# Delta-rule attention with two MoE layers on one core: heads split by parity, state products in 64 by 64 tiles, slot order remade

## The chip, the cores and the metric

One Trainium2 chip, one core. The metric is the device time of the whole program in microseconds, a median over runs of the same program; lower is better. TensorE (PE) multiplies, VectorE (DVE), ScalarE (ACT) and GpSimd (POOL) work elementwise, SyncE (SP) issues the transfers.

## What is computed

The reference is a recurrence over 768 tokens for 4 batches of 8 heads of width 48, then two MoE layers on its output:

```python
for t in range(S):
    y[:, :, t] = einsum('bhd,bhde->bhe', q[:, :, t], state)
    v_old = einsum('bhde,bhd->bhe', state, kt)
    state = state + bt * einsum('bhd,bhe->bhde', kt, vt - v_old)
x = y.transpose(0, 2, 1, 3).reshape(B * S, H * D)       # 3072 x 384
p = domain_probs / domain_probs.sum(-1)
x = sum over 4 experts e of p[:, e] * (relu(x @ w1[e]) @ w2[e])      # 384 -> 1024 -> 384
out = (sigmoid(x @ w_gate) * (x @ w_val)) @ w_out                    # 384 -> 1536 -> 384
```

Here k is divided by its length first.

## The kernel before

The program has three stages, one after the other: attention (with half of expert 0 woven in), the experts, the gated layer. The change lies in attention alone, in `delta_rule_attention`.

**Tiles.** The tokens are cut into 6 chunks of 128, the 32 heads into two groups of 16. A window is one chunk of one group, so there are 12 windows, w = 0 to 11, and windows w and w + 2 belong to the same heads. The state lies in `S[p]` (p = w % 2) as 8 pairs of heads: the even head of a pair in partitions 0 to 63, in columns [.., 0, :], the odd head in partitions 64 to 127, in columns [.., 1, :]; the other two corners stay zero. The heads' keys and queries, transposed, lie in `KQ[p]` in the same way (index 0 keys times beta, index 1 queries), 128 tokens wide. `A32` is the masked key by key product, `QK` the query by key product, `XTf` the inverse that solves the window's recurrence.

**Steps of a window.** Each step is written once per engine, in functions `lev` (the inverse), `rec` (the recurrence), `pre` (preparation) and `moe` (half of expert 0, on tokens of earlier windows). `lev`: l0 to l4 invert 32 by 32 blocks by doubling, in float16: TensorE multiplies at four places of the array, DVE masks and transposes (L640, L642), ACT copies; then blocks, quads (POOL L493 to L504), m32y, m32z, m64y, m64z join the blocks. `rec`, for o = 0 and 1, each with a bank of its own, `rbank[o]`:
- z (PE L838): the state's share for every token; DVE L662 then makes R = beta v - z, ACT copies it to `Rf`.
- u0 (PE L855), au_a and au_b (PE L828, helper `halves`: A by U, 4 heads each), R2 (DVE L667), u2 (PE L868), Uu (DVE L674).
- y: first part (PE L875) state by queries, all 128 rows and columns of the array, both heads of a pair at once; second part (PE L879) `Uu` by `QK`, accumulated on it. ACT copies it to `yhi`, DVE makes `ylo` (L679), SP stores them.
- s (PE L887): the window's addition to the state, and sum (DVE L686), which adds it to `S[p]`.

`pre`: square, lengths, norm (L694 to L709), unit (POOL L536), turn (transpose the keys, PE L895, ACT copy, DVE L716), product (PE L903, DVE L727 mask to `A32`, L731 to `Ah`), first (POOL L527, DVE L720), value (POOL L516), turn_q and product_q (the same for queries, DVE L738 to `QK`). `moe`: up (PE L950), relu (ACT L628), low (DVE L745), down (PE L959), weigh (DVE L752).

**Halves.** Before, `rec`'s o is a half: heads 0 to 7 of the window in `rbank[0]`, heads 8 to 15 in `rbank[1]`. z of one o is 4 pairs by 2 token halves, 8 matmuls of 96 columns with 128 rows and 64 columns of weights, so each pair's zero corners are multiplied too.

**Order.** The order of all steps is written out by hand in `slot` (L205 to L285): slot w runs the inverse and z of window w, the recurrence of window w - 1 (function `r`), the preparation of window w + 1 (function `n`) and `moe` of window w - 2. `run` calls the slots, then a tail. Every engine walks through the same list and does the steps that it has code for, in this order; between engines there are only semaphores (`wait_ge`, or `past`, which leaves out waits on nothing). So a step's place in the list sets its place in the queue of every engine that takes part in it.

The line of z before, as an example of a step:

```python
last = mm(out[qs, 2 * D * i:2 * D * (i + 1)], KQ[p][:, 4 * o + i, 0, qs],
          S[p][:, 4 * o + i, :, 0:D], start=True, stop=True)
```

Of the kernel before, what the change touches and what calls it, by code (L numbers as in the profile page):

```python
# [7 lines left out]
F32 = mybir.dt.float32  # L8
# [58 lines left out]
def delta_rule_attention(nc, q, k, v, beta, consts, places, x_hi, x_lo, ident, id_in, early, room, x_first, x_first_in):  # L67
# [9 lines left out]
    with ctx:  # L77
# [126 lines left out]
        def slot(w, p, lev, rec, pre, moe):  # L204
# [6 lines left out]

            def n(step, which=None):
                if has_next:
                    pre(step, w + 1, 1 - p, which)
# [15 lines left out]
            if w > 1:  # L230
                rec("sum", w - 2, p, 1)
# [14 lines left out]
            pre("turn_q", w, p, 0)  # L246
# [3 lines left out]
            r("au_b", 0)  # L250
            pre("turn_q", w, p, 1)
# [29 lines left out]
            n("first", 0)  # L281
            n("first", 1)
            down(m, 0, 2, 3)
            pre("product_q", w, p, 1)
            r("s", 1)  # L285

        def run(lev, rec, pre, moe):
# [16 lines left out]
            for o in range(2):  # L304
                rec("u2", NW - 1, 1, o)
            for o in range(2):
                rec("y", NW - 1, 1, o)
# [17 lines left out]
        def half(hf):  # L325
            return slice(HH * hf, HH * hf + HH)

# [27 lines left out]
        with nc.Block() as block:  # L355

            @block.sync
            def _(sp):
# [24 lines left out]
                def store_y(w, o):  # L383
                    tok = first_token(w, o)
                    sp.wait_ge(yh_done, 2 * w + o + 1)
                    sp.wait_ge(yl_done, 2 * w + o + 1)
                    for par in range(2):
                        for src, dst in ((yhi[o], x_hi), (ylo[o], x_lo)):
                            rows = dst.rearrange("(j two d) n -> two d j n", two=2, d=D)[par]
                            sp.dma_start(rows[:, :, tok:tok + P],  # L390
                                         src[DP * par:DP * par + D, :, :].bitcast(F32)).then_inc(y_out[o], 16)
# [70 lines left out]
            def _(pool):  # L462
# [22 lines left out]
                def lev(step, w, p, hf):  # L485
# [147 lines left out]
            def _(dve):  # L633
# [24 lines left out]
                def rec(step, w, p, o):  # L658
                    if step == "z":
                        dve.wait_ge(z_rdy, 2 * w + o + 1)  # L660
                        dve.wait_ge(vb_done, w + 1)
                        nc.vector.tensor_tensor(R[p][o][:, :, :], vb[:, half(o), :], thin(rbank[o]),  # L662
# [18 lines left out]
                    if step == "sum":  # L681
                        dve.wait_ge(ds_rdy, 2 * w + o + 1)
                        for i in range(2):
                            rows = slice(DP * i, DP * i + DP)
                            part = S[p][rows, four(o), i, 0:D]
                            last = nc.vector.tensor_tensor(part, part, rbank[o][rows, 0:4 * D]  # L686
                                                           .rearrange("p (h d) -> p h d", d=D), ALU.add)
                        last.then_inc(s_done, 1)

                def pre(step, w, p, which):  # L690
# [30 lines left out]
                    if step == "product":  # L721
# [3 lines left out]
                        past(dve, au_rdy, 2 * (w - 2) + which + 1)  # L725
# [33 lines left out]
            def _(pe):  # L759
# [64 lines left out]
                def halves(out, o, heads, stat, mov):  # L824

                    for h in heads:
                        for qs in (slice(0, DP), slice(DP, P)):
                            last = mm(thin(out)[qs, h, :], stat[:, HH * o + h, qs], mov[:, h, :], start=True, stop=True)  # L828
                    return last

                def rec(step, w, p, o):
                    out = rbank[o]
                    if step == "z":
                        past(pe, r2_done, 2 * (w - 1) + o + 1)
                        past(pe, s_done, 2 * (w - 2) + o + 1)
                        for i in range(4):
                            for qs in (slice(0, DP), slice(DP, P)):
                                last = mm(out[qs, 2 * D * i:2 * D * (i + 1)], KQ[p][:, 4 * o + i, 0, qs],  # L838
                                          S[p][:, 4 * o + i, :, 0:D], start=True, stop=True)
                        last.then_inc(z_rdy, 1)  # L840
                    if step == "u0":
# [7 lines left out]
                        pe.wait_ge(sp_done, 2 * w + o + 1)  # L849
                        if o == 0:  # L850
                            pe.wait_ge(fx_done, w + 1)
                        else:
                            pe.wait_ge(ft_done, w + 1)
                        for h in range(HH):
                            last = mm(thin(out)[:, h, :], XTf[:, HH * o + h, :], Rf[o][:, h, :],  # L855
                                      start=True, stop=True)
                        last.then_inc(u0_rdy, 1)
                    if step == "au_a":
                        pe.wait_ge(u0_done, 2 * w + o + 1)
                        halves(out, o, range(HH // 2), A32[p], U0[o])  # L860
                    if step == "au_b":
                        halves(out, o, range(HH // 2, HH), A32[p], U0[o]).then_inc(au_rdy, 1)
                    if step == "u2":
# [3 lines left out]
                        for h in range(HH):  # L867
                            last = mm(thin(out)[:, h, :], XTf[:, HH * o + h, :], R2[o][:, h, :],  # L868
                                      start=True, stop=True)
                        last.then_inc(u2_rdy, 1)  # L870
                    if step == "y":
# [682 lines left out]
```

## Time and profile before

| what | value |
|---|---|
| median of 3 runs | 1660.06 us (1657.88 to 1660.65) |
| the profiled execution | 1657.13 us, of which the span of instructions is 1655.3 us |
| busy over the span | PE 97%, PEld 87%, DVE 39%, ACT 26%, POOL 17% |
| mean granted TensorE clock | 0.993 |

PE is TensorE's matmuls, PEld its weight loads, which overlap them. A matmul's record lasts longer than its share of the array, since records overlap: how long a step holds the engine is read from its start to the start of the next step. Slots begin with l0 of the float16 inverse; in the trace they start at 131.06, 166.97, 202.13, 237.61, 272.50, 307.65, 342.81 and 377.95 us, and the next at 414.22. A float32 matmul shows as two records.

### The profile page before, as it was taken

What the parts mean: (1) busy time and instruction counts of PE and PEld (TensorE: products, weight loads), DVE (VectorE), ACT (ScalarE), POOL (GpSimd) and SP (SyncE); (2) the same over time, 40 slices, a digit from 0 to 9 for tenths busy, and PEclk for the clock granted to TensorE, in tenths of its full rate; (3) what the DMA queues carried; (4) which work ended last, traced back from release to release, by engine and by line L of the source; (5) the groups of instructions that cost most, each with busy time, mean ns of one, the idle gap of its engine ahead of it and who ended that gap; (6) DMA issues with size and microseconds to landing.
All of it is one profiled execution on the core that took longest, in us unless ns stands there. A gap on an engine that the chain in (4) does not pass through costs nothing. (4 is left out here: it accounts for less than half of the span.)

```text
span 1655.3 us, 36213 instructions
## 1 busy us (share of the span) xinstructions
PE 1606.2 (97%) x15206; PEld 1432.1 (87%) x15206; DVE 652.0 (39%) x1193; ACT 433.5 (26%) x852; POOL 279.1 (17%) x404
## 2 busy tenths in 40 slices
PE   5999999999989999999999999999899999999999
PEld 3788888888879999999999999999788888888887
DVE  5778888887533222222222222222342222222222
ACT  3344444443323113111221111111243222222222
POOL 4655445555201203000030000000000000000000
PEclk9899999999999999999999999999999999999999
DMA  5335434542265241112311121110030000000000
GB/s 133 75 85 140 116 93 111 124 101 69 80 226 213 76 153 39 39 38 73 118 39 38 58 85 39 39 43 33 29 115 20 1 20 0 20 0 19 0 20 19
DMA packets 171736, 113.31 MB, mean 68 GB/s; under 512 B 82224, under 2 KB 151216, under 8 KB 171600
## 3 DMA queue, kind: packets, MB, share of 16 engines
q1 hardware_dynamic: 171600, 111.33, 22.8%
q8 instruction: 106, 1.74, 0.4%
q14 instruction: 30, 0.25, 0.0%
HBM read 92.43 MB, written 18.87 MB: 67 GB/s over the span
## 5 line engine op out<-in xcount | busy, mean ns | idle before, releaser
L1170 DVE SCALAR_TENSOR_TENSOR hl<-ebank,hh 128x512 fp32r<-128x512 f32 x168 | 116.2, 692 | 497.1 <-ACT hh L1133 497.1
L1133 ACT ACTIVATE hh<-ebank 128x512 fp32r<-128x512 f32 x168 | 100.4, 598 | 577.7 <-PE ebank L1201 577.7
L1201 PE MATMUL ebank<-w2h,hh 128*128 128x384 f32 x672 | 226.3, 337 | 0.0
L1199 PE MATMUL ebank<-w2l,hh 128*128 128x384 f32 x672 | 226.1, 337 | 0.0
L1200 PE MATMUL ebank<-w2h,hl 128*128 128x384 f32 x672 | 225.5, 336 | 0.0
L1395 DVE TENSOR_TENSOR prod<-gbank,gate 128x512 f32<-128x512 f32 x72 | 49.6, 689 | 209.9 <-ACT gate L1342 209.9
L1199 PEld LDWEIGHTS ebank<-w2l,hh 128*128 128x128 f32 x672 | 126.2, 188 | 6.7 <-DVE w2l L1157 0.2
L1200 PEld LDWEIGHTS ebank<-w2h,hl 128*128 128x128 f32 x672 | 126.1, 188 | 6.0
L1201 PEld LDWEIGHTS ebank<-w2h,hh 128*128 128x128 f32 x672 | 126.1, 188 | 0.0
L1320 POOL COPY stage<-acc 128x1536 f32 (+1 forms) x5 | 7.4, 1474 | 601.8 <-POOLq L1059 323.6
L1199 PE MATMUL ebank<-room,w1h 128*128 128x512 f32 x252 | 98.8, 392 | 4.3 <-DVE w1l L1157 4.3
L1201 PE MATMUL ebank<-room,w1h 128*128 128x512 f32 x252 | 100.0, 397 | 0.0
L1200 PE MATMUL ebank<-room,w1l 128*128 128x512 f32 x252 | 99.8, 396 | 0.0
L1201 PE MATMUL ebank<-xh,w1h 128*128 128x512 f32 x252 | 99.5, 395 | 0.0
L1200 PE MATMUL ebank<-xh,w1l 128*128 128x512 f32 x252 | 99.3, 394 | 0.0
L1429 PE MATMUL gbank<-wol,mh 128*128 128x384 f32 x288 | 98.4, 342 | 0.7 <-DVE ml L1399 0.7
L1199 PE MATMUL ebank<-xl,w1h 128*128 128x512 f32 x252 | 98.0, 389 | 0.0
L1342 ACT ACTIVATE gate<-gbank 128x512 f32<-128x512 f32 x72 | 42.9, 596 | 209.3 <-PE gbank L1431 209.3
L1431 PE MATMUL gbank<-woh,mh 128*128 128x384 f32 x288 | 97.1, 337 | 0.0
L1430 PE MATMUL gbank<-woh,ml 128*128 128x384 f32 x288 | 96.8, 336 | 0.0
L560 ACT ACTIVATE XY<-bank 128x256 f16<-128x256 f32 (+1 forms) x120 | 55.3, 472 | 130.0 <-DVE Yt L640 129.2
L1103 POOL TENSOR_TENSOR w1l<-w1raw,w1h 128x1024 fp32r<-128x1024 f32 x9 | 21.4, 2408 | 370.2 <-ACT w1h L1116 370.2
(173 smaller groups left out, 3266.2 us busy)
## 6 DMA issues: line engine op xcount, KB each, us to landing
room<-x_hi SPq DMA_DIRECT2D x12, 768.0 KB, 4.3
room<-x_lo SPq DMA_DIRECT2D x12, 768.0 KB, 5.8
xh<-x_hi SPq DMA_DIRECT2D x12, 768.0 KB, 4.3
xl<-x_lo SPq DMA_DIRECT2D x12, 768.0 KB, 5.8
brep<-in_beta SPq DMA_DIRECT2D x24, 256.0 KB, 5.5
k_raw<-in_k SPq DMA_DIRECT2D x12, 384.0 KB, 4.5
v_raw<-in_v SPq DMA_DIRECT2D x12, 384.0 KB, 6.4
q<-in_q SPq DMA_DIRECT2D x12, 384.0 KB, 5.6
```

The lines of the kernel that those rows point to most:

```text
L560: return nc.scalar.activation(dst, src, ACT.Copy, scale=scale)
L1103: last = nc.gpsimd.tensor_tensor(parts[1][:, t, :], raw[:, t, :], parts[0][:, t, :].bitcast(F32), ALU.subtract)
L1133: nc.scalar.activation(hs[i][0][:, :], bank[i][:, :], ACT.Relu).then_inc(hh_done, 1)
L1170: nc.vector.scalar_tensor_tensor(out=hs[i][1][:, :], in0=bank[i][:, :], scalar=0.0, in1=hs[i][0][:, :].bitcast(F32), op0=ALU.max, op1=ALU. ...
L1199: mm(dst, stat[0], mov[1], start=first, stop=False)
L1200: mm(dst, stat[1], mov[0], start=False, stop=False)
L1201: return mm(dst, stat[0], mov[0], start=False, stop=last)
L1342: nc.scalar.activation(gate[:, :], bank[f % 2][:, :], ACT.Sigmoid).then_inc(gate_done, 1)
L1395: nc.vector.tensor_tensor(prod[:, :], bank[2 + f % 2][:, :], gate[:, :], ALU.mult)\
L1429: mm(dst, stat[0], mov[1], start=first, stop=False)
L1430: mm(dst, stat[1], mov[0], start=False, stop=False)
L1431: return mm(dst, stat[0], mov[0], start=False, stop=last)
```

## The change

It assigns `rec`'s o by parity: o = 0 are the even heads of the window, o = 1 the odd ones, and pair i gives one head to each. With it:
- z is one step for all 16 heads. Each head is a product of its own 64 rows (no zero corners) and 48 columns, in two token halves: 32 matmuls, at four places of the array (row half by parity, column half by tokens).
- y's first part is a step of its own, y_s, for all heads, with 64 by 64 weights: row half by parity, column half by which half of the window the pair is in. y keeps the second part.
- s is one step for all heads; sum is one operation per o, of 64x384.
- waits that were for one half are now for both, where a step reads both.
- the order in `slot` is remade. The stores of y take other slices.

```diff
@@ slot
             pre("value", w, p, None)
             both("l0")
-            if w > 1:
-                rec("sum", w - 2, p, 1)
+            r2("sum", 1)
             r("u0", 0)
@@
             n("unit", 1)
             r("au_a", 0)
-            pre("turn_q", w, p, 0)
+            r("au_b", 0)
             up(0)
             moe("low", m, 0)
             both("l3")
-            r("au_b", 0)
-            pre("turn_q", w, p, 1)
+            r("au_a", 1)
+            pre("turn_q", w, p, 0)
             up(1)
             moe("low", m, 1)
             both("l4")
             both("blocks")
             both("quads")
-            r("au_a", 1)
+            r("au_b", 1)
+            pre("turn_q", w, p, 1)
             n("turn", 0)
-            rec("z", w, p, 0)
             both("m32y")
-            r("au_b", 1)
             up(2)
             moe("low", m, 2)
+            rec("z", w, p, 0)
+            rec("z", w, p, 1)
             n("turn", 1)
-            r("u2", 0)
-            rec("z", w, p, 1)
             up(3)
             moe("low", m, 3)
+            r("u2", 0)
             r("u2", 1)
             both("m32z")
             n("product", 0)
+            r("y_s", 0)
             r("y", 0)
             both("m64y")
             n("product", 1)
+            r("y", 1)
             down(m, 0, 0, 1)
+            pre("product_q", w, p, 0)
             both("m64z")
-            r("y", 1)
-            pre("product_q", w, p, 0)
+            n("first", 0)
+            n("first", 1)
             r("s", 0)
             r("sum", 0)
-            n("first", 0)
-            n("first", 1)
             down(m, 0, 2, 3)
             pre("product_q", w, p, 1)
-            r("s", 1)
@@ DVE, sum
-                        for i in range(2):
-                            rows = slice(DP * i, DP * i + DP)
-                            part = S[p][rows, four(o), i, 0:D]
...
+                        rows = slice(DP * o, DP * o + DP)
+                        part = S[p][rows, :, o, 0:D]
+                        nc.vector.tensor_tensor(part, part, thin(rbank[o])[rows], ALU.add).then_inc(s_done, 1)
@@ TensorE
-                    if step == "z":
-                        past(pe, r2_done, 2 * (w - 1) + o + 1)
-                        past(pe, s_done, 2 * (w - 2) + o + 1)
-                        for i in range(4):
+                    if step == "z" and o == 0:
+                        past(pe, r2_done, 2 * w)
+                        past(pe, s_done, 2 * (w - 1))
+                        for i in range(NP):
                             for qs in (slice(0, DP), slice(DP, P)):
-                                last = mm(out[qs, 2 * D * i:2 * D * (i + 1)], KQ[p][:, 4 * o + i, 0, qs],
-                                          S[p][:, 4 * o + i, :, 0:D], start=True, stop=True)
-                        last.then_inc(z_rdy, 1)
+                                for par in range(2):
+                                    last = mm(thin(rbank[par])[qs, i, :], KQ[p][rows(par), i, 0, qs],
+                                              S[p][rows(par), i, par, 0:D], start=True, stop=True)
+                        last.then_inc(z_rdy, 2)
...
+                    if step == "y_s":
+                        pe.wait_ge(u_done, 2 * (w + 1))
+                        for i in range(4):
+                            for c in range(2):
+                                for par in range(2):
+                                    mm(wide(rbank[par])[rows(c), i, :], S[p][rows(par), 4 * c + i, par, :],
+                                       KQ[p][rows(par), 4 * c + i, 1, :], start=i == 0, stop=False,
+                                       skip_group_check=True)
                     if step == "y":
-                        pe.wait_ge(u_done, 2 * w + o + 1)
-                        pe.wait_ge(qk_done, 4 * w + 2 * o + 2)
-                        for i in range(4):
-                            mm(wide(out)[:, i, :], S[p][:, 4 * o + i, :, :].rearrange("p i d -> p (i d)"),
-                               KQ[p][:, 4 * o + i, 1, :], start=i == 0, stop=False, skip_group_check=True)
+                        if o == 0:
+                            pe.wait_ge(qk_done, 4 * (w + 1))
...
-                    if step == "s":
-                        pe.wait_ge(yl_done, 2 * w + o + 1)
-                        for h in range(HH):
-                            r = DP * (h % 2)
-                            last = mm(out[r:r + DP, D * (h // 2):D * (h // 2 + 1)], kn64[w % 3][:, HH * o + h, :],
-                                      Uu[o][:, h, 0:D], start=True, stop=True)
-                        last.then_inc(ds_rdy, 1)
+                    if step == "s" and o == 0:
+                        pe.wait_ge(yl_done, 2 * (w + 1))
+                        for i in range(NP):
+                            for par in range(2):
+                                last = mm(thin(rbank[par])[rows(par), i, :], kn64[w % 3][:, 2 * i + par, :],
+                                          Uu[par][:, i, 0:D], start=True, stop=True)
+                        last.then_inc(ds_rdy, 2)
@@ other waits
-                        past(pool, u2_rdy, 2 * (w - 1) + hf + 1)
+                        past(pool, u2_rdy, 2 * w)
-                        past(dve, au_rdy, 2 * (w - 2) + which + 1)
+                        past(dve, au_rdy, 2 * (w - 1))
-                        past(dve, yt_rdy, 2 * (w - 1) + which + 1)
+                        past(dve, yt_rdy, 2 * w)
```

In u0, au, u2 and y the index of a head changes from `HH * o + h` to `2 * i + o`, and u0 waits for the inverse of all heads. In the tail after the last slot, y_s stands ahead of the two y.

## Rows read from the trace of the kernel before

**Rows 1.** The page's second part: busy tenths of 40 slices, granted clock.
```profile
PE   5999999999989999999999999999899999999999
...
PEclk9899999999999999999999999999999999999999
```

**Rows 2.** Busy time in eight slots: length, then each engine's us (xinstructions), clock, DMA.
```profile
core 0: us, PE busy (x) PEld busy (x) DVE busy (x) ACT busy (x) POOL busy (x), PEclk, DMA share, GB/s
...
237.61:272.50 34.89, 34.54 (x784) 30.84 (x781) 29.00 (x63) 15.31 (x35) 17.57 (x29) 1.00 0.46 109
...
sum 283.16, PE 278.08 PEld 247.58 DVE 232.25 ACT 123.22 POOL 140.54; mean PE 34.76 PEld 30.95 DVE 29.03 ACT 15.40 POOL 17.57
```

**Rows 3.** Timeline of TensorE, one slot: start us, duration us, instruction.
```profile
243.49 0.69 PE L789 MATMUL bank<-XY,Yn 32*32 32x64 f16 x64
244.12 0.67 PE L828 MATMUL bank<-U,A 128*64 128x48 f32 x16
...
249.25 0.80 PE L789 MATMUL bank<-XY,Yn 32*32 32x32 f16 x64
249.98 0.67 PE L828 MATMUL bank<-U,A 128*64 128x48 f32 x16
250.58 0.66 PE L895 MATMUL bank<-ident,kn 128*128 128x128 f32 x4
251.17 0.88 PE L838 MATMUL bank<-S,KQ 128*64 128x96 f32 x16
251.98 0.56 PE L795 MATMUL bank<-Xn,Ah 32*32 32x32 f16 x32
252.47 0.67 PE L828 MATMUL bank<-U,A 128*64 128x48 f32 x16
...
260.06 1.16 PE L875 MATMUL bank<-KQ,S 128*128 128x128 f32 x8
261.15 1.09 PE L879 MATMUL bank<-QK,Uu 128*64 128x128 f32 x16
262.17 0.69 PE L814 MATMUL bank<-Xab,Ah 64*64 64x64 f16 x16
262.79 1.16 PE L903 MATMUL bank<-KQ,kT 64*128 64x128 f32 x16
...
268.95 0.67 PE L887 MATMUL bank<-Uu,kn 128*64 128x48 f32 x16
269.55 0.44 PE L959 MATMUL bank<-w2half_l,hs_h 128*128 128x384 f32 x1
```

**Rows 4.** Groups by line and shape, 0 to 520 us: busy us, mean ns.
```profile
L875 PE MATMUL bank<-KQ,S 128*128 128x128 f32 x192 | 27.8, 288 | 0.0
...
L838 PE MATMUL bank<-S,KQ 128*64 128x96 f32 x384 | 21.2, 252 | 0.0
...
L887 PE MATMUL bank<-Uu,kn 128*64 128x48 f32 x320 | 13.4, 226 | 0.0
```

**Rows 5.** Timeline of DVE, from l0 to l4, and at the slot's end.
```profile
238.33 0.42 DVE L640 TENSOR_TENSOR Yt<-bank,c 128x256 f16<-128x256 f32 x1
...
239.94 0.68 DVE L686 TENSOR_TENSOR S<-S,bank 64x192 f32<-64x192 f32 x2
...
243.99 0.42 DVE L640 TENSOR_TENSOR Yt<-bank,c 128x256 f16<-128x256 f32 x1 [0.28 <-PE bank L789]
...
249.09 0.45 DVE L642 STREAM_TRANSPOSE Yn<-Yt 128x256 f16<-128x256 f16 x1
249.46 0.52 DVE L667 TENSOR_TENSOR room<-R,bank 128x384 fp32r<-128x384 f32 x1
...
272.02 1.29 DVE L738 TENSOR_TENSOR QK<-bank,c 128x512 f32<-128x512 f32 x2
273.22 0.41 DVE L640 TENSOR_TENSOR Yt<-bank,c 128x256 f16<-128x256 f32 x1
```

**Rows 6.** Timeline of GpSimd, step first, both halves.
```profile
263.47 3.71 POOL L527 TENSOR_TENSOR XY<-Ah,c 32x256 f16<-32x256 f16 x4 [2.98 <-DVE Ah L731]
267.53 2.82 POOL L527 TENSOR_TENSOR XY<-Ah,c 32x256 f16<-32x256 f16 x4 [0.34 <-POOL XY L527]
```

More of the change, by code:

```diff
@@ L210, in r, with r2 @@
                     rec(step, w - 1, 1 - p, o)
+            def r2(step, o):
+                if w > 1:
+                    rec(step, w - 2, p, o)
             def n(step, which=None):
@@ L305, in run @@
                 rec("u2", NW - 1, 1, o)
+            rec("y_s", NW - 1, 1, 0)
             for o in range(2):
@@ L383, in store_y @@
                 def store_y(w, o):
-                    tok = first_token(w, o)
                     sp.wait_ge(yh_done, 2 * w + o + 1)
                     sp.wait_ge(yl_done, 2 * w + o + 1)
-                    for par in range(2):
+                    for c in range(2):
+                        tok = first_token(w, c)
                         for src, dst in ((yhi[o], x_hi), (ylo[o], x_lo)):
-                            rows = dst.rearrange("(j two d) n -> two d j n", two=2, d=D)[par]
+                            rows = dst.rearrange("(j two d) n -> two d j n", two=2, d=D)[o]
                             sp.dma_start(rows[:, :, tok:tok + P],
-                                         src[DP * par:DP * par + D, :, :].bitcast(F32)).then_inc(y_out[o], 16)
+                                         src[DP * c:DP * c + D, :, :].bitcast(F32)).then_inc(y_out[o], 16)
                 def load_x(m):
@@ L661, in rec @@
                         dve.wait_ge(vb_done, w + 1)
-                        nc.vector.tensor_tensor(R[p][o][:, :, :], vb[:, half(o), :], thin(rbank[o]),
+                        nc.vector.tensor_tensor(R[p][o][:, :, :], vb[:, parity(o), :], thin(rbank[o]),
                                                 ALU.subtract).then_inc(r_done, 1)
@@ L848, in rec @@
                         pe.wait_ge(mt_done, 2 * (w + 1))
[L849 to L853, printed above, removed]
[L854 to L855 removed]
+                        pe.wait_ge(sp_done, 2 * (w + 1))
+                        pe.wait_ge(fx_done, w + 1)
+                        pe.wait_ge(ft_done, w + 1)
+                        for i in range(NP):
+                            last = mm(thin(out)[:, i, :], XTf[:, 2 * i + o, :], Rf[o][:, i, :],
                                       start=True, stop=True)
@@ L866, in rec @@
                             pe.wait_ge(r_done, 2 * (w + 1) + o + 1)
-                        for h in range(HH):
-                            last = mm(thin(out)[:, h, :], XTf[:, HH * o + h, :], R2[o][:, h, :],
+                        for i in range(NP):
+                            last = mm(thin(out)[:, i, :], XTf[:, 2 * i + o, :], R2[o][:, i, :],
                                       start=True, stop=True)
                         last.then_inc(u2_rdy, 1)
+                    if step == "y_s":
+                        pe.wait_ge(u_done, 2 * (w + 1))
+                        for i in range(4):
+                            for c in range(2):
+                                for par in range(2):
+                                    mm(wide(rbank[par])[rows(c), i, :], S[p][rows(par), 4 * c + i, par, :],
+                                       KQ[p][rows(par), 4 * c + i, 1, :], start=i == 0, stop=False,
+                                       skip_group_check=True)
@@ L877, in rec @@
-                        for i in range(4):
-                            for h in range(2):
-                                last = mm(wide(out)[DP * h:DP * h + DP, i, :], Uu[o][:, 2 * i + h, :],
-                                          QK[:, HH * o + 2 * i + h, :], start=False, stop=True,
+                            for c in range(2):
+                                last = mm(wide(out)[rows(c), i, :], Uu[o][:, 4 * c + i, :],
+                                          QK[:, 2 * (4 * c + i) + o, :], start=False, stop=True,
```

19 lines of the change are left out of this document (10 added, 9 removed).

## The prediction

> **What bounds the kernel now.** I read the page's slices first: TensorE is nine tenths busy or more in nearly all of them and its granted clock is full after the first slices [rows 1]. Nothing but its time counts, then, unless the change opens gaps. The change touches only the attention stage, twelve slots of one window each. Cutting the trace at the slot starts gives, for eight slots in a row, 283.16 us with TensorE busy for 278.08; one slot is 34.89 us, TensorE busy in 34.54 and DVE in 29.00 [rows 2]. So the slot is TensorE's, with DVE next, 5.9 us behind over the slot. The timeline of TensorE then shows what each step costs: not its busy time but the distance from its start to the start of the next step, since matmuls overlap. That is how I price every step below.
>
> **How tiles at several places cost.** Three float16 steps show it. 64 matmuls at four places (32 by 32, 64 columns) start at 243.49 and the next step starts at 244.12: 0.63 us. 32 matmuls at two places take 251.98 to 252.47, 0.49 us. 16 matmuls at one place take 262.17 to 262.79, 0.62 us [rows 3]. Each step is 16 rounds, in which every place does one. So time goes by rounds and not by matmuls, as far as four places.
>
> An f32 matmul is two records (the z step's 8 matmuls stand as x16 [rows 3], and 384 records over 12 windows [rows 4]). Two float32 steps fix the rate: with two places, 8 rounds of 128 columns (y's second part) take 1.02 us, 8 rounds of 96 columns (z, 251.17 to 251.98) 0.81 [rows 3], so 0.21/(8x32) = 0.82 ns a column and round, and 0.18 us are fixed (filling and draining). With 48 columns this would be 0.18 + 0.31 = 0.49, but the A by U half takes 0.60 (249.98 to 250.58), as does s (268.95 to 269.55) [rows 3]. There the round is held at about 0.055 us by the load of the 64 weight columns.
>
> **The change, part by part.** Per window:
> - z. Removed: two steps of 0.81 = 1.62 us. Added: one step of 32 f32 matmuls of 48 columns, 64 records at four places, so 16 rounds, each held by 64 weight columns as in the A by U step. Twice 0.60 less one fixed part (0.15) is 1.05 us. Saved: 0.57. Bounds: 16 rounds by the 48 columns alone, 0.18 + 0.63 = 0.81; two places at a time only, 32 rounds, four times 0.60 less three fixed parts, 1.95.
> - y's first part. Removed: two runs of 8 records with full 128 by 128 weights, 260.06 to 261.15, 1.09 us each [rows 3], so 2.18. Added: 16 matmuls of 128 columns, 32 records, 8 rounds at four places: as y's second part, 1.02. Saved: 1.16. Bounds: at two places 16 rounds, 1.02 + 0.84 = 1.86; there is no cheaper row for 128 columns.
> - y's second part, u0, A by U and u2 have the same matmuls as before, only with other heads: nothing.
> - s. Two steps of 0.60 become one of 1.05: 0.15 saved, in the ten windows for which s runs (x320, 32 records a window [rows 4]).
> Sum on TensorE: 12 x (0.57 + 1.16) + 10 x 0.15 = 22.3 us.
>
> - DVE's sum. Four operations of 64x192 per window (0.68 us per two [rows 5]) become two of 64x384; R2's 128x384 from the same kind of bank takes 0.52. Some 0.3 us less on DVE per slot, all off TensorE's path. The strided head slices of R's subtraction leave its element count; nothing.
> - Merged waits. z now needs both R2 and both sums; up(2) and the transposes stand in between and cover R2's 0.52. GpSimd's quads now wait for u2 of both parities, so both begin some 3 us later; first for heads 0 to 7 starts at 263.47 and waits for Ah in any case [rows 6], which covers it. y_s waits for both Uu, but stands behind product 0 (1.09 us). s waits for the second ylo, behind down, product_q and m64z. The stores of y have other slices and the same eight transfers, and the load of x still waits for all of them: nothing.
>
> **What is late next.** From l0 to l4 DVE has no slack: it works from 238.33 to 249.54 in the slot, with one gap of 0.28 us in it [rows 5], while l4's second half on TensorE needs its last transpose (249.09, 0.45 long). The new order adds to this chain in two places. First, product_q 1 is now TensorE's last step of the slot, where s 1 (0.60) stood behind it; its two masks on DVE (272.02 to 273.22) thus come 0.60 later against l0. Second, au_b 0 moves before l3, so R2 (0.52) goes ahead of low 0 and l3's four operations, where it ran behind them at 249.46. Off go 0.2 of the sum and the gap of 0.28. Net the last transpose is 0.64 later. TensorE itself reaches l4 0.2 later (an A by U half, 0.60, for a query transpose, 0.39), and already waits a little there (l4 is 0.80 long where its fellows are 0.69 [rows 3]). So 0.4 us of new waiting per slot, in the 10 slots that prepare a next window: 4 us. First's second transpose may also hold DVE at the slot's end: GpSimd takes 3.71 and 2.82 us for the two [rows 6] and by my count ends about 0.5 us before sum 0 is wanted, no more.
>
> Total: 22.3 - 4 = 18.3 us. The profiled execution took 1657.13 us (span 1655.3), which gives 1638.8. The median of the three runs is 1660.06, 2.9 above; measured against it the change gives **1642 us**. The stages behind attention are TensorE's too (nines in the slices [rows 1]) and simply start earlier.
>
> **The rivals.**
> 1. DVE takes more back. If first is late by the 0.5 us that I counted as its margin, or DVE's operations stretch beside GpSimd, l4 (and l1) wait 1.1 us rather than 0.4 per slot: 22.3 - 11 = 11 us gained, 1649. For it: DVE is without slack there [rows 5]. Against: 5.9 us of DVE idle elsewhere in the slot [rows 2].
> 2. Weight loads don't overlap matmuls in the same rows of the array. Two of the four places share their rows. Then a round of z is a load and a stream, 0.053 + 0.040, and 16 rounds with 0.13 are 1.62: nothing saved; y's first part is 8 x (0.053 + 0.107) + 0.17 = 1.45, saving 0.73. In all 12 x 0.73 + 1.5 - 4 = 6 us, 1654. Against: both places of A by U use all 128 rows, and 8 rounds take 0.60, 0.075 each with everything [rows 3], below 0.093.
> This is the rule of the Trainium skill ("TensorE: Matmul & The Clock Gate", Part 3, the mechanism of row and column tiling): a weight load overlaps matmuls in flight only when the row group differs. By that rule the time would be 1654; the A by U rows speak against it.
> 3. **Slower:** only two places work at a time in float32, because the two records of one matmul stand one behind the other at the same place and the third and fourth place are four to six records further on. Its place is z and y_s: 1.95 instead of 1.62 and 1.86 instead of 2.18, so together nothing is saved; s gives 1.5 us and the waits before l4 cost 4: 1663. It decides from the point where z and y_s together take over 3.6 us (3.80 now, less the 0.2 that the waits cost above what s gives). For it: no float32 step of before has more than two places. Against: two places do overlap fully in spite of the double records, and four do in float16 [rows 3].
> 4. It doesn't do what it says: four places work, but the saved TensorE time comes back as waits at once, since DVE and GpSimd in truth pace the slot: 1658 to 1661. DVE's 29.00 of 34.89 [rows 2] says no.
>
> **Chances.** Forecast 0.62 (its own range 1638 to 1646), rival 1 0.15, rival 2 0.06, rival 3 0.10, rival 4 0.07. The range 1637 to 1654 holds the forecast, rivals 1 and 2 and, below, a z at its lower bound (3 us). What a measurement can tell is 0.2%, 3.3 us: faster 0.83, same 0.07, slower 0.10.
>
> **What would show it.** In the changed kernel's timeline: z as one step x64 of about 1.05 us to the next start, y_s x32 of about 1.02, s x32 of 1.05; slots of some 33.5 us; l4 at 1.0 to 1.2 with DVE's transposes named before it. If z shows 1.9 and y_s 1.8, rival 3 is right; 1.6 and 1.45, rival 2; short steps but slots above 34, rival 1 or 4, and the waits will name the step.

## The result, and the profile after

The changed kernel takes **1652.81 us**, median of 20 runs (1646.41 to 1657.96), against 1659.01 us (1654.8 to 1664.28, also 20 runs) of the kernel before on the same chip: a ratio of 0.9964, 95% interval 0.9952 to 0.9975. That is faster, by 6 us where 18 were forecast, and inside the range given. The profiled execution of the changed kernel took 1654.34 us, its span is 1652.6 us and its mean granted clock 0.988; before it was 1657.13, 1655.3 and 0.993.

The page's slices of the changed kernel, which answer to [rows 1]:

```profile
PE   4899999999989999999999999999899999999999
...
PEclk9899999999999999999999999999999999999999
```

The new steps in one slot, in TensorE's timeline (start, duration, instruction), beside [rows 3]:

```profile
217.85 0.44 PE L793 MATMUL bank<-XY,Yn 32*32 32x32 f16 x32
218.64 0.37 PE L793 MATMUL bank<-XY,Yn 32*32 32x32 f16 x32 [0.35 <-DVE Yn L649]
218.94 0.67 PE L832 MATMUL bank<-U,A 128*64 128x48 f32 x16
...
222.32 1.15 PE L846 MATMUL bank<-S,KQ 64*64 64x48 f32 x64
223.40 0.66 PE L906 MATMUL bank<-ident,kn 128*128 128x128 f32 x4
...
228.42 1.10 PE L882 MATMUL bank<-KQ,S 64*64 64x128 f32 x32
229.46 1.09 PE L890 MATMUL bank<-QK,Uu 128*64 128x128 f32 x16
```

z holds the engine for 223.40 - 222.32 = 1.08 us (1.05 forecast), y_s for 1.04 (1.02 forecast). l4 is 218.94 - 217.85 = 1.09 long (forecast 1.0 to 1.2), with DVE's transpose named in the middle of it. So far the forecast reads like the trace. The same eight slots as in [rows 2] show where the rest is:

```profile
132.37:170.46 38.09, 35.41 (x830) 31.61 (x828) 28.59 (x61) 15.38 (x35) 17.52 (x30) 0.91 0.53 141
170.46:205.89 35.43, 33.22 (x830) 29.43 (x828) 28.76 (x61) 15.04 (x35) 17.74 (x30) 1.00 0.45 107
205.89:239.58 33.69, 33.00 (x830) 29.52 (x828) 28.55 (x61) 15.04 (x35) 17.56 (x30) 1.00 0.47 112
239.58:275.37 35.79, 33.53 (x830) 29.69 (x828) 28.61 (x61) 15.04 (x35) 17.49 (x30) 1.00 0.46 106
...
377.47:412.99 35.52, 34.78 (x831) 30.91 (x829) 28.66 (x61) 15.04 (x35) 17.54 (x30) 0.95 0.28 70
sum 280.62, PE 268.82 PEld 239.38 DVE 228.53 ACT 120.84 POOL 139.81; mean PE 33.60 PEld 29.92 DVE 28.57 ACT 15.11 POOL 17.48
```

The slots are no longer alike. The third row, 33.69 us, is near the forecast's 33.5; the first is 4.4 us longer, at a granted clock of 0.91. The mean is 35.1 us. By the prediction's own signs, short steps in slots above 34 us mean rival 1 or 4, and the waits were to name the step. TensorE was busy for 278.08 of 283.16 us before; now it is busy for 268.82 of 280.62. Its work fell by 9.3 us and its idle time rose from 5.1 to 11.8. Its waits in these slots, before and then after (waited for, us in total, times, longest):

```profile
PE bank L789 <- issue: 2.4, 6, 0.7
PE bank L789 <- DVE Yn L642: 0.3, 1, 0.3
PE bank L855 <- issue: 0.2, 1, 0.2
PE bank L828 <- issue: 0.2, 1, 0.2
```

```profile
PE bank L961 <- issue: 2.4, 1, 2.4
PE bank L793 <- issue: 2.4, 5, 0.8
PE bank L793 <- DVE Yn L649: 1.7, 5, 0.4
PE bank L882 <- issue: 1.4, 1, 1.4
PE bank L906 <- issue: 1.0, 1, 1.0
PE bank L861 <- issue: 0.6, 3, 0.3
PE bank L799 <- issue: 0.3, 1, 0.3
```

"issue" is a stop that no semaphore explains. There were 2.8 us of it, now there are 8.1. The longest lies inside one step, between two matmuls that wait for nothing:

```profile
140.71 0.28 PE L961 MATMUL bank<-xs_l,w1half_h 128*128 128x256 f32 x1
143.42 0.58 PE L961 MATMUL bank<-xs_h,w1half_l 128*128 128x256 f32 x1 [2.43 <-issue]
143.80 0.41 PE L961 MATMUL bank<-xs_h,w1half_h 128*128 128x256 f32 x1
...
148.76 0.41 PE L961 MATMUL bank<-xs_h,w1half_h 128*128 128x256 f32 x1
149.10 0.69 PE L793 MATMUL bank<-XY,Yn 32*32 32x32 f16 x64
```

Behind it each matmul of this step takes 0.41 where it took 0.28, until 149: the granted clock is at the lower of its two levels (1.2 GHz) for 6.8 us, from 143.3 to 150.1 us, right behind the stop. The next longest is in y_s:

```profile
262.43 1.08 PE L882 MATMUL bank<-KQ,S 64*64 64x128 f32 x27
264.88 0.44 PE L882 MATMUL bank<-KQ,S 64*64 64x128 f32 x5 [1.37 <-issue]
```

**Stretch by stretch** (spans of the two profiled executions, 2.7 us apart):

| stretch | before | after | change | forecast |
|---|---|---|---|---|
| start to l0 of slot 3 | 131.1 | 132.4 | +1.3 | about -4 |
| slots 3 to 10 | 283.2 | 280.6 | -2.5 | -12 |
| slot 11 and tail, to the long "up" | 43.4 | 41.6 | -1.8 | about -3 |
| the rest | 1197.7 | 1198.0 | +0.3 | 0 |

For slots 3 to 10, take each step from its start to the next one's, and subtract the shortest of the same step in the eight slots. The sum of the shortest, a slot with nothing late, is 34.6 us before and 32.65 after: 1.95 saved, forecast 1.88 (0.57 + 1.16 + 0.15). The excess over that is 6.4 us before and 19.4 after. Of the 13 more, 5.3 are the new "issue" stops, 1.4 the waits for DVE's transposes, and some 4 are steps that run at the lower clock: 2.3 at 144 to 149 us, behind the long stop, and 1.6 at 399 to 402 us. The second stretch has no stop ahead of it: the waits of its slot, 377.47 to 412.99, are 0.5 us in all, for transposes. What lowered the clock there stays open. The last 2.4 us lie in pieces of some 0.3 us and less.

**Slots 0 to 2** are GpSimd's in the changed kernel (runs 1 and 8). In slot 1 it splits the expert weights, and the new order puts the normalization of the domain probabilities (it hangs on turn_q 1) on DVE beside that:

```profile
72.81 3.47 POOL L489 TENSOR_TENSOR w1half_l<-w1raw,w1half_h 128x1536 fp32r<-128x1536 f32 x1
76.25 3.43 POOL L489 TENSOR_TENSOR w2half_l<-w1raw,w2half_h 128x1536 fp32r<-128x1536 f32 x1
```
```profile
73.61 2.71 DVE L1015 TENSOR_SCALAR part_out<-part_out 128x24 f32<-128x24 f32 x1
76.35 0.30 DVE L1017 RECIPROCAL part_out<-part_out 128x24 f32<-128x24 f32 x1
76.69 3.11 DVE L1019 TENSOR_TENSOR pn<-part_out 128x96 f32<-128x96 f32 x1
```
```profile
81.13 2.25 PE L874 MATMUL bank<-room 128*128 128x48 f32 x13 [3.27 <-DVE R L669]
```

The two DVE operations took 0.84 and 1.11 us before. Now each ends right behind the subtraction that it runs beside, 0.04 us behind 76.28 and 0.12 behind 79.68. TensorE waits 3.27 us for the R behind them.

**The tail.** The last window's eight stores (SyncE's queue: start, us of issuing) stand one behind the other:

```profile
455.21 0.32 SPq L397 DMA_DIRECT2D x_hi<-yhi  x1
...
458.58 0.46 SPq L397 DMA_DIRECT2D x_lo<-ylo  x1
```

Before, the first began at 457.00, beside the second y, and the last ended at 460.94; now the last ends at 459.04. TensorE is 3.0 us earlier at the end of y, the stores only 1.9. The last window's "up", which needs them read back, waits 1.73 us where it waited 0.63.

### The profile page after: what moved, and what is told of

Same layout as the page of the kernel before. It is cut to its first block and busy times, and to the rows that moved or that the text cites. A ratio compares the mean times of both kernels' runs of the same rounds, so it can differ in the third digit from the quotient of the medians.

```text
span 1652.6 us, 37312 instructions
## 1 busy us (share of the span) xinstructions
PE 1592.8 (96%) x15782; PEld 1419.3 (86%) x15782; DVE 651.6 (39%) x1173; ACT 431.1 (26%) x852; POOL 275.8 (17%) x404
```

## Experiments

Twelve kernels. Ratios are to the kernel before on the same chip, with 95% intervals. "Slots 3 to 10" and "issue" are from each run's one profiled execution, the latter the sum of TensorE's issue waits in those slots; run 6's was its slowest (1701.74 us), run 5's its fastest, run 12's its slowest (1643.87). The kernel before had a median of 1658.52 us beside runs 1 to 4, 1659.57 beside 5 to 8 and 1657.72 beside 9 to 12, on another chip, so across these groups the ratios are to be compared and not the medians.

| run | median us | ratio | slots 3 to 10 | PE records in them | issue us |
|---|---|---|---|---|---|
| before | | 1 | 283.2 | 6244 | 2.8 |
| the change | 1652.81 | 0.9964 | 280.6 | 6627 | 8.1 |
| 1: the normalization moved | 1652.13 | 0.9963 | 278.4 | 6627 | 8.0 |
| 2: and au_b 0 later | 1651.13 | 0.9950 | 274.9 | 6626 | 8.1 |
| 8: and the split cut | 1647.06 | 0.9922 | 276.4 | 6630 | 9.6 |
| 12: and half of l1 to l3 | 1639.73 | 0.9891 | 271.1 | 5858 | 3.1 |
| 5: half of l1 to l3 on run 1 | 1652.29 | 0.9960 | 271.3 | 5858 | 1.9 |
| 7: wide z | 1655.15 | 0.9977 | 279.6 | 6370 | 9.5 |
| 3: before, no loads | 1657.02 | 1.0002 | 282.1 | 6244 | 2.9 |
| 4: run 1, no loads | 1649.77 | 0.9948 | 274.1 | 6627 | 6.5 |
| 9: before, the split cut | 1659.61 | 1.0016 | 286.1 | 6246 | 4.8 |
| 6: before, l4 twice | 1689.33 | 1.0173 | 310.4 | 6760 | 12.6 |
| 10: the old order | 1693.64 | 1.0207 | 306.9 | 6628 | 3.1 |

**1. Normalization out of slot 1.**

```diff
-                    if step == "turn_q" and which == 1 and w == 1:
-                        early.normalize(dve, p_in, p_steps)
@@ DVE, behind the reduce of lengths
+                        if w == 2:
+                            early.normalize(dve, p_in, p_steps)
```

> The changed kernel with one edit: the normalization of the MoE probabilities (four DVE operations, once, in slot 1) moves from the second query transpose to right behind the lengths of window 2, some 12 us earlier. Theory (its place was moved by the new slot order onto GpSimd's two 128x1536 subtractions, where two of its operations took 2.71 and 3.11 us instead of 0.84 and 1.11): the four take about 2.3 us again, the gap of 3.2 us ahead of u2 in slot 1 goes, and the time falls by 3 to 4 us, to a ratio of about 0.994 against the kernel before. Rival (slot 1 is held by something else, such as the merged waits): the gap stays and the time with it, ratio 0.9964.

1652.13 us, 0.9963 (0.9948 to 0.9979): nothing gained. The time is the rival's, but the gap did go, as the theory said. Slot 1 is 35.3 us instead of 43.0, but slot 2 is 39.2 instead of 34.3, and slot 3 starts at 130.9, 1.5 us earlier than in the change. What is late next stands in the timelines of TensorE and DVE:

```profile
94.72 0.39 PE L793 MATMUL bank<-Ah,Yn 32*32 32x32 f16 x32 [2.62 <-DVE Yn L724]
```
```profile
94.13 0.45 DVE L724 STREAM_TRANSPOSE Yn<-XY 128x256 f16<-128x256 f16 x1 [2.71 <-POOL XY L534]
```

l0 waits for GpSimd's "first", which runs late behind the split.

**2. au_b 0 behind l3 again**, on run 1.

```diff
             r("au_a", 0)
-            r("au_b", 0)
             up(0)
             moe("low", m, 0)
             both("l3")
+            r("au_b", 0)
             r("au_a", 1)
```

> As the kernel with the early normalization, and au_b 0 goes back behind l3 (so R2 of the even heads stands behind l3's four operations on DVE, as before the change). Theory of the DVE chain: l4's excess falls from 0.5 to about 0.1 us in each of ten slots, 4 us, ratio about 0.9915. Rival (TensorE's instruction stream is what falls behind, and a shorter wait at l4 only brings its next stall nearer): l4's wait falls, but less than half of it shows in the time, ratio 0.993 to 0.994.

1651.13 us, 0.9950 (0.9930 to 0.9970). The waits for transposes are gone, and slots 3 to 10 of the profiled execution take 274.9 us, 3.5 less than in run 1. The median moves by 1 us only, which the intervals can't tell from none; the issue waits are still 8.1 us. The theory's 0.9915 is out; what the rival said, that less than half of it shows, holds.

**3 and 4. No loads in the middle**: the kernel before, and run 1, without the loads of k, v, beta and q for windows 2 to 11 (the windows compute on the first two's data).

```diff
-                    if w + 2 < NW:
-                        sp.wait_ge(ku_done, 2 * (w + 1))
-                        load_k(w + 2)
@@ the same for load_v, load_b and load_q
```

> The kernel before, without the loads of k, v, q and beta for windows 2 to 11 (the windows compute on the data of windows 0 and 1). Theory of the instruction stream (stalls in the middle of a step, with no semaphore, come while instruction fetches queue behind those loads): the few such stalls of the kernel before go, 0.3 to 0.5 us a slot, so about 4 us less, ratio 0.997 to 0.998. Rival (mid-step stalls are not fetches): ratio 1.000.

> The changed kernel with the early normalization and without the same loads. Theory of the instruction stream: the mid-step stalls (1 to 3 us in some slots) go too, all slots after the second take 33.3 to 33.8 us, and the kernel is 16 to 18 us faster than the kernel before without loads, ratio about 0.987 against the kernel before. Rival (the missing time is in waits between the engines): slots vary as with the loads, and the distance to the kernel before without loads stays at 8 to 10 us, ratio about 0.992.

1657.02 us, 1.0002 (0.9986 to 1.0017), and 1649.77 us, 0.9948 (0.9928 to 0.9967), 2.4 us under run 1, with overlapping intervals. Run 3 has its rival's time. Run 4 lies far above the theory's 0.987, and above the rival's 0.992 too: stops of up to 1.5 us inside steps remain, 6.5 us in all. If these loads make instructions late, it is a small part of it. The loads of the expert weights and of the earlier windows' output are left in.

**5. Half of the inverse's matmuls**, on run 1: l1 to l3 work at two of the four places from window 2 on, so they keep their rounds with half the instructions. Blocks 1 and 3 of the inverse are left out.

```diff
-                            for b in range(NB):
+                            for b in range(0, NB, 2) if w >= 2 and 1 <= n <= 3 else range(NB):
```

> The changed kernel with the early normalization (1652.1 us), and in the windows from 2 on, l1 to l3 do only two of their four places: 96 matmuls or 192 instructions fewer in each slot, while each step keeps its 16 rounds (0.6 us). Left out: blocks 1 and 3 of the float16 inverses. Theory of the instruction stream (the mid-step stalls come because TensorE's instructions run out, now that there are 96 more of them in a shorter slot): the stalls of 1 to 2 us in the middle of up, turn and y_s go, slots from the third on take 33.2 to 33.8 us, 7 to 9 us less in all, 1644, ratio about 0.991. Rival (the stalls belong to the new 64 by 64 tiles or to waits between engines): 1651 to 1653, since the array's own time is the same.

1652.29 us, 0.9960 (0.9946 to 0.9974): as run 1, the rival's number. The profiled execution, 1647.44 us, was the fastest of the six, and there the long stops are gone:

```profile
PE bank L793 <- DVE Yn L649: 5.2, 15, 0.4
PE bank L799 <- issue: 1.3, 3, 0.6
PE bank L818 <- issue: 0.3, 1, 0.3
PE bank L861 <- issue: 0.3, 1, 0.3
```

The median doesn't show the gain that the trace of this fastest execution suggests. The clock may hold a part of it: over the six runs its median is 0.988, where run 1 has 0.990. Why it is lower isn't known. Run 12 repeats the test.

**6. More instructions**, in the kernel before: l4's matmuls are issued twice, 64 more a slot, with as many weight loads.

```diff
-                            for b in range(NB):
+                            for b in (*range(NB), *range(NB)) if n == 4 else range(NB):
```

> The kernel before with each of l4's 64 matmuls issued twice: 64 matmuls or 128 instructions more in each slot, nothing else. The array's own price is 16 more rounds of 0.025 us, 0.4 us a slot, 5 us in all. Theory of the instruction stream: mid-step stalls as in the changed kernel appear on top, 0.5 to 1.5 us a slot, in all 10 to 20 us, ratio 1.006 to 1.012. Rival (the stream isn't short; stalls belong to the new tiles): 4 to 6 us, ratio 1.003.

**1689.33 us**, 1.0173 (1.0155 to 1.0192), 29 us slower by the ratio. The array's share of the added matmuls is 0.54 us per slot (the doubled step holds the engine for 1.14 us, l4 for 0.60), 6.5 us in all. The theory said 10 to 20 us: its direction is right, the size above it. One stop of its trace, in the middle of the doubled step:

```profile
418.68 0.95 PE L789 MATMUL bank<-XY,Yn 32*32 32x32 f16 x97
421.90 0.37 PE L789 MATMUL bank<-XY,Yn 32*32 32x32 f16 x31 [2.26 <-issue]
```

There are four of 1.6 to 2.3 us in slots 3 to 10, each followed by 3.4 to 10 us at the lower clock, and the mean clock of those slots is 0.95.

**7. z with few instructions**, on run 2: 16 matmuls with 128 rows and 96 columns, as before the change, in one step, and R in four operations.

```diff
-                                for par in range(2):
-                                    last = mm(thin(rbank[par])[qs, i, :], KQ[p][rows(par), i, 0, qs],
-                                              S[p][rows(par), i, par, 0:D], start=True, stop=True)
+                                last = mm(rbank[i // 4][qs, 2 * D * (i % 4):2 * D * (i % 4 + 1)],
+                                          KQ[p][:, i, 0, qs], S[p][:, i, :, 0:D], start=True, stop=True)
```

> The kernel with early normalization and au_b 0 behind l3 (1651.1 us), but z with the full 128 rows and 96 columns again, in one step: 16 matmuls (32 records) instead of 32 (64 records); R reads it from two banks in four operations. So only y's first part has the 64 by 64 tiles. By the array's time alone z takes 1.47 instead of 1.07 us, 0.4 more a slot: 1656, ratio 0.998. Theory of the instruction stream: 64 fewer instructions a slot give that back, since the stalls shrink by at least as much: 1649 to 1652, ratio 0.994 to 0.996.

1655.15 us, 0.9977 (0.9959 to 0.9994), 4.0 us slower than run 2, though the intervals overlap. That is what the array alone gives (0.998), and the theory's 0.994 to 0.996 is missed: 16 matmuls fewer a window (32 records, and as many weight loads) don't buy z's saving back, and the issue waits stay at 9.5 us. So their sum doesn't go by the count of instructions alone.

**8. The split cut in two**, on run 2: GpSimd splits the first expert matrix in slot 1 and the second in slot 2.

```diff
-                        if w == 2 and which == 1:
-                            split()
-                            pool.wait_ge(w_split, 4)
+                        if w in (2, 3) and which == 1:
+                            split(w - 2)
+                            pool.wait_ge(w_split, 2 * (w - 1))
```

> The kernel with early normalization and au_b 0 behind l3 (1651.1 us), with GpSimd's split of expert 0's first half weights in two: w1's part in slot 1 as before, w2's part (one copy of 1.5 and one subtraction of 3.5 us) in slot 2. Theory (slots 0 to 2 are not TensorE's but GpSimd's: first in slot 1 ends late behind the 10 us of splitting, and l0 waits 2.6 us for it, so what TensorE saves there is lost): the start of slot 3 moves from 131.8 to 127 to 129 us and the time falls by 3 to 5 us, ratio about 0.9925. Rival (these slots are held by the transfers or by ACT): no move, 0.995.

**1647.06 us**, 0.9922 (0.9909 to 0.9935), the fastest version that computes everything. Slot 3 starts at 127.8 us, 4.0 earlier than in run 2, as the theory said. The medians are 4.1 us apart, the intervals overlap a little, and slots 3 to 10 are 1.5 us longer in this profiled execution.

**9. The same cut in the kernel before.**

> The kernel before, with GpSimd's split of the expert weights cut in two: the first matrix in slot 1, the second in slot 2 (before, both in slot 1). Theory (slots 0 to 2 are bound by GpSimd, in the kernel before less than in the changed one, as its TensorE needs longer there): the wait of 2.2 us at 95.3 us goes, ratio 0.9987 (about 1656.8). Rival 1 (the kernel before was bound there as much as the changed one, so the whole 4.6 us between the versions with and without the cut come back): 0.9972. Rival 2 (TensorE sets slots 0 to 2 of the kernel before): 1.000.

1659.61 us, 1.0016 (1.0003 to 1.0030): a little slower where the theory and rival 1 said faster; rival 2's 1.000 is nearest. The cut puts a subtraction (GpSimd, 70.89 to 74.41 us) beside the normalization of slot 1:

```profile
71.22 3.31 DVE L1009 TENSOR_TENSOR pn<-part_out 128x96 f32<-128x96 f32 x1
```

It was 1.11 us before. TensorE then waits 3.0 us for the transpose behind it, and its clock is at the lower level from 74.8 to 85.0 us; slot 1 takes 46.0 us (39.5 before), slot 2 34.8 (38.4). So this run doesn't say what GpSimd alone costs the kernel before.

**10 and 11. The old order for the new steps**: the changed kernel with au_b 0, turn_q, au_a 1, au_b 1 and down at their old places, s last and both sums behind the next l0; 11 adds the cut of run 8.

```diff
             both("l0")
+            r2("sum", 0)
             r2("sum", 1)
@@ the slot's end
-            r("s", 0)
-            r("sum", 0)
             down(m, 0, 2, 3)
             pre("product_q", w, p, 1)
+            r("s", 0)
```

> The changed kernel with the order of before as far as the new steps allow: au_b 0 behind l3, turn_q, au_a 1, au_b 1 and down at their old places, s as the last step of the slot, both sums behind the next l0; z, u2 and y_s stay where the change put them. Normalization is at its old place, too. Theory (the new order costs 0.4 to 0.8 us per slot before l4 and the step above it, and 2 to 3 us in slot 1, the tiles alone are worth what the array saves): ratio 0.994, l4 back to its 0.80 us. Rival 1 (instructions reach TensorE no faster, so what the order gives back goes into other stalls): 0.9964 as the change. Rival 2 (the old order was chosen for the old steps: s and the sums now come too late for l1 of the next slot): 0.998 or slower, with a wait for DVE in l0 or l1.

> The run above with the split of the expert weights cut in two. Theory: 4 to 5 us less than the run above, 0.9912. Rival (GpSimd isn't what binds slots 0 to 2 with this order): as the run above.

**1693.64 us**, 1.0207 (1.0183 to 1.0232), and 1694.71 us, 1.0207 (1.0187 to 1.0226): a miss. Rival 2 has the direction (the sums come too late), but the time is 38 us above the 0.998 that it begins at, and the wait stands in u0. Run 11 gains nothing over run 10, as its rival said. Each of run 10's eight slots has this wait, in TensorE's timeline and its cause in DVE's:

```profile
332.21 1.04 PE L861 MATMUL bank<-room 128*128 128x48 f32 x8 [2.04 <-DVE S L692]
```
```profile
331.24 0.45 DVE L649 STREAM_TRANSPOSE Yn<-Yt 128x256 f16<-128x256 f16 x1
331.61 1.10 DVE L692 TENSOR_TENSOR S<-S,bank 64x384 f32<-64x384 f32 x2
```

u0 waits for both sums, which stand on DVE behind l0's four operations: 16.4 us in eight slots. The rest is the clock. In these slots it is 0.92 on average, and every one of these waits of 2 us goes with a stretch of 3.4 to 10 us at 1.2 GHz that begins within 2 us of its end:

```profile
211.56:250.91 39.35, 37.03 (x833) 33.13 (x829) 28.54 (x61) 15.25 (x35) 17.08 (x29) 0.87 0.40 96
```

The placing of the sums made this, so the run says nothing on what the old order would be worth with sum 0 in its place. It says what a wait costs: 2 us of waiting and, in slots 3 to 10, about as much again in slower work.

**12. Half of the inverse's matmuls on run 8** (blocks 1 and 3 left out, as in run 5).

> The fastest version so far (0.9922: the change, normalization moved, au_b 0 behind l3, the split cut in two) with steps l1 to l3 of windows 2 to 11 at two of the four places, 192 TensorE instructions fewer per slot with the same array time; blocks 1 and 3 of the inverse are left out. Theory (late instructions and the halved clock behind such stalls cost what is missing in slots 3 to 11): 3 to 5 us less, 0.990 or below. Rival (as the median of the earlier run with fewer instructions said: nothing): 0.992.

**1639.73 us**, 0.9891 (0.9874 to 0.9907). The median is 7.3 us under run 8's, but the kernel before is 1.9 us faster on this chip; by the ratios it is 5 us, with intervals that just miss each other. The theory expected 3 to 5 and 0.990 or below, the rival 0.992. The array's share is not it: undisturbed, l1 to l3 hold the engine for 1.97 us at two places and for 2.02 at four. Its windows:

```profile
231.59:264.74 33.15, 32.59 (x734) 29.16 (x732) 28.44 (x61) 14.94 (x35) 17.61 (x30) 1.00 0.47 114
...
297.88:332.50 34.62, 33.12 (x734) 29.39 (x732) 28.61 (x61) 14.93 (x35) 17.61 (x30) 1.00 0.46 109
...
sum 271.05, PE 263.77 PEld 235.43 DVE 228.04 ACT 119.81 POOL 138.29; mean PE 32.97 PEld 29.43 DVE 28.50 ACT 14.98 POOL 17.29
```

Five of the eight slots are within 0.3 us of each other, and the sum is 5.3 us less than in run 8.

## Why the prediction was right and wrong

- **The terms on TensorE's array** were right: z 1.08, y_s 1.04, s 1.07 us, and 1.95 us saved per undisturbed slot for a forecast 1.88. Rival 3 (two places at a time) and rival 2 (weight loads don't overlap in shared rows) would have shown z at 1.9 or 1.6; both are out. z's 64 records start in 0.93 us, a round of four places each 58.5 ns, where rival 2 put 93 ns. Rival 2 was the rule of the Trainium skill ("TensorE: Matmul & The Clock Gate", Part 3) that a load overlaps matmuls in flight only when the row group differs. The trace disagrees with it: z's four places use two row groups, and the loads for all four start within 20 ns, 15 ns behind the start of the matmuls of the round before.
- **DVE before l4** was right in place and size: l4 is 1.09 us and its excess about 0.5. Over slots 3 to 10 the waits for transposes are 1.7 us in all, half of what was charged (8 times 0.4). In the slots without it another stop or a slower step stands ahead of l4, which may have hidden it. Run 2 took them out. Rival 1 named the right engine for a loss that is small.
- **The step that failed: "nothing counts, then, unless the change opens gaps".** The prediction priced rounds of the array and put two things at nothing: the supply of instructions to TensorE, and the clock. The change issues some 47 more matmul records and as many weight loads in each slot (784 to 830 PE records, 781 to 828 PEld). In slots 3 to 10 the issue stops rose from 2.8 to 8.1 us, and steps at the lower clock cost some 4 us more: 9.2 us, of which 1.6 have no stop ahead of them. These slots fall 9.5 us short. The array and the transposes came out 2.4 us better than forecast, and the small pieces took as much. That more instructions bring such stops is shown by run 6, without any of the new tiles: 128 more a slot cost 29 us for 6.5 of array. Taking 192 a slot away at the same number of rounds gained about 5 us in run 12 and nothing in the median of run 5. The traces agree: three of kernels with the old tiles have 2.8 to 4.8 us of issue stops in these slots, five with the change's 830 records 6.5 to 9.6. (Run 10, with as many records and 16.4 us of other waits, has 3.1.) In rival 4's words the time came back as waits at once, but not by DVE or GpSimd.
- **The clock, over all runs.** The 20 runs of the change have a median clock of 0.990; the kernel before has 0.992 to 0.993 in the experiments' runs. At 1.5 us per 0.001 (below) this is an estimated 3 to 4.5 us of the 12 that are missing; the sum has no term for it.
- **Twelve windows were counted where nine have TensorE as bound.** The readings [rows 2] began at 131 us; slots 0 to 2 were taken to be like the others. In the changed kernel GpSimd's split and "first" bound them: about 4 us forecast there, 1.3 us lost. Runs 1 and 8 show it: taking the wait of slot 1 away moves it to slot 2, and relieving GpSimd starts slot 3 4.0 us earlier. What the change itself lost there is the normalization that turn_q carries with it, beside GpSimd's subtraction. The prediction followed turn_q's transposes and not what hangs on its place.
- **"The stores of y: nothing"** was wrong in the tail by about 1.1 us. With y_s for all heads first, both y end together, and eight issues of up to 0.47 us stand behind them instead of four. The prediction counted the transfers and not their queue. In the tail y_s also waits 0.65 us for Uu.
- **Rival 4** gave 1658 to 1661 and falls with the result.
- **The range**, 1637 to 1654, holds the result by luck. Its upper end stood there for rival 2, whose mechanism the trace rules out, and no part of it was for late instructions or for the clock.

**What the stops wait for.** Instructions arrive in transfers of 16 KB on a queue of their own. The profile's pages list it (packets, MB, share), before and after:

```profile
q8 instruction: 106, 1.74, 0.4%
q8 instruction: 110, 1.80, 0.4%
```

The transfers are TensorE's: the change has 1152 PE and PEld records more and 4 transfers more, run 6 has 1536 matmuls and loads more and 6 transfers more, about one for 256 to 290. They come 3.3 to 9 us apart. The stop at 264.88 us ends 1.44 us behind the end of a transfer (263.44), and so do nearly all. The fourteen traces have 36 issue stops of 0.8 us and more between 127 and 415 us. In 35 of them TensorE resumes 1.2 to 1.65 us behind the end of a transfer; only one moment in nine or ten lies 1.1 to 1.7 us behind one. So these stops end when instructions arrive. This is a reading of traces: no run changed the transfers by themselves.

**What stays open.** Why a transfer is late, and why one execution has more stops than another, isn't settled. A long interval alone is not enough: the trace of the kernel before has five over 8 us and no issue stop over 0.7 us. Run 5 had no gain in the median while run 12, nearly the same edit on another base, had the expected one; run 7, with 16 matmuls a window fewer than run 2, kept its stops. Why the clock is lower in some executions without a long stop isn't known either.

## What to carry to other kernels

Price a change of tiling on a full engine in three currencies: rounds of the array, instructions per microsecond, and what a gap does to the clock. More and smaller matmuls that save time on the array can give more than half of it back, as here, where the stream of instructions is already dense. Cut the timeline from its first slot and ask of each stage who bounds it before multiplying by the number of windows, and follow what else is keyed to the name of a step before moving it.

## What was not expected of the hardware

- **Four places in float32.** The two records of each f32 matmul don't keep the other places waiting: the four places of a round start 7 ns apart, and the next round 58.5 ns later.
- **A stop without a semaphore, of 0.8 to 3.3 us inside a step**, on a TensorE that is 96 to 98% busy. The profile calls it "issue"; it ended 1.2 to 1.65 us behind a transfer of instructions in 35 of 36 cases. It is to be looked for in the waits list of any long unrolled program.
- **The clock behind a gap.** After each of run 10's eight waits of 2 us, and after stops of 2.0 to 3.3 us in the change and in runs 6, 8, 9 and 12, TensorE was granted 1.2 GHz for 3.4 to 10 us. It wasn't after a stop of 1.92 us in run 7, nor after 1.37 in the change. Over the 20 runs of the changed kernel the time falls by about 1.5 us for each 0.001 of mean granted clock (0.986 goes with 1657, 0.993 with 1647 and 1649); some two thirds of the spread from run to run go with it.
- **DVE beside GpSimd.** A multiplication of 96 elements per partition took 0.26 us in run 1, where GpSimd was idle. It took 1.11 us before, beside a cast on GpSimd, and 3.11 and 3.31 us in the change and in run 9, beside a 3.5 us subtraction of 1536 columns. In these three it ended 0.11 to 0.12 us behind GpSimd's operation, however early it had begun; one of 24 elements that took 2.71 us ended 0.04 behind.
